# Linear attention, greedy routing and two feed-forward layers: chunk scans two ahead, fixed weights split during the search

### What does this kernel compute?

```python
# attention: batch 4, 8 heads, 768 tokens, head_dim 48
for t in range(S):
    state = alpha[:, :, t, :, None] * state + einsum('bhd,bhe->bhde', k[:, :, t], v[:, :, t])
    y[:, :, t] = einsum('bhd,bhde->bhe', q[:, :, t], state)
# routing: 3072 tokens of width 384, 8 experts of 384 tokens each, in order of -(x @ w_gate)
for idx in argsort(-(x @ w_gate).flatten()):
    tok, e = idx // E, idx % E
    if assigned[tok] >= 0 or counts[e] >= cap: continue
    assigned[tok] = e; counts[e] += 1
out[mask_e] = relu(x[mask_e] @ w1[e]) @ w2[e]          # w1: 384x1024, w2: 1024x384
# last layer: w_in 384x2048, w_out 2048x384
h = relu(x @ w_in); out = (h * h) @ w_out
```

### What does the change do?

VectorE scans chunk c+2 while chunk c is worked on (it was c+1), with three buffers for `rest`; the order in a chunk is backward scan, both masks, forward scan, state. The state scaling goes from GpSimd to ScalarE, as four multiplications with a column as the factor. The fixed weights are no longer split during the attention. Three pieces are loaded before the last batch, nine after the attention, into memory that the attention has left. ScalarE makes the high part; TensorE forms the low part in a bank, as identity times raw plus minus identity times `hi`, in 24 jobs of 512 columns: four before the first search, two after each odd answer of its eight steps, four behind the answer that numbers the slots. ScalarE copies them out. GpSimd no longer splits anything. (TensorE waits for all low parts before it transposes the first tokens.)

```diff
...
         ident = sb("ident", [P, P], fp32)
+        minus = sb("minus", [P, P], f32r)
         from_on = sb("from_on", [P, P], bf16)
...
             v_sb = sb("v_sb", [C, NC, DM], fp32, early)
-            rest = sb("rest", [R, 2, NP * G], fp32, early)
+            rest = sb("rest", [R, 3, NP * G], fp32, early)
             fwd = sb("fwd", [R, 2, NP * G], fp32, early)
...
             causal = sb("causal", [C, C], fp32, early)
+        with ExitStack() as between:
+            sb("over_w1_hi", [P, DB * F1], fp32, between)
+            staged = sb("staged", [P, 3 * SLOTS, PIECE], fp32, between)
         w1_hi = sb("w1_hi", [P, DB * F1], f32r)
...
         h_ps = bank[3:6]
+        low_ps = (bank[0], bank[1], bank[3], bank[4])
         route_ps = bank[7]
...
         s_fix = sem("s_fix")
+        s_low = sem("s_low")
+        s_stage = [sem(f"s_stage{i}") for i in range(PC_FIX)]
...
-        FIX_AT = {2 + n * (NT - 5) // (PC_FIX - 1): n for n in range(PC_FIX)}
-
-        def fixed_at(b, c):
-
-            return FIX_AT.get(b * NC + c)
-
-        assert len(FIX_AT) == PC_FIX and PC_FIX % SLOTS == 0 and PC_EXP % SLOTS == 0 and PC_EXP == 6
+        def stage(n):
+
+            if n < SLOTS:
+                return raw[:, n, :]
+            return staged[:, n - SLOTS, :]
+
+        assert PC_FIX == 4 * SLOTS and PC_FIX % SLOTS == 0 and PC_EXP % SLOTS == 0 and PC_EXP == 6
...
-                need(sp, s_whi, n - SLOTS + 1)
-                need(sp, s_fix, n - SLOTS + 1)
                 src, at = (w_in, n) if n < PC_IN else (w_out, n - PC_IN)
                 flat = src.rearrange("p a n -> p (a n)")
-                sp.dma_start(raw[:, n % SLOTS, :], flat[:, at * PIECE:(at + 1) * PIECE]).then_inc(s_raw[n % SLOTS], 16)
+                sp.dma_start(stage(n), flat[:, at * PIECE:(at + 1) * PIECE]).then_inc(s_stage[n], 16)
...
                     store_rows(b, c)
-                    n = fixed_at(b, c - 1) if c else fixed_at(b - 1, NC - 1)
-                    if n is not None and n + SLOTS < PC_FIX:
-                        load_fixed(n + SLOTS)
-
-            for n in range(SLOTS):
+
+            for b in range(B):
+                if b == B - 1:
+                    for n in range(SLOTS):
+                        load_fixed(n)
+                turn(b)
+            for n in range(SLOTS, PC_FIX):
                 load_fixed(n)
-            for b in range(B):
-                turn(b)
-
...
                     flat = (w1, w2)[n % 2][bass.ds(e, 1)].rearrange("o p a n -> (o p) (a n)")
-                    need(sp, s_whi, PC_FIX + PC_EXP * r + n - SLOTS + 1)
+                    need(sp, s_whi, 1 + PC_FIX + PC_EXP * r + n - SLOTS + 1)
                     if isinstance(r, int) and r == 0 and n < SLOTS:
-                        need(sp, s_fix, PC_FIX - SLOTS + n + 1)
+                        need(sp, s_fix, 2 * (n + 1))
                     else:
...
                 need(pool, s_rest, b * NC + c + 1)
-                gp.tensor_tensor(k_sb[:, c], k_sb[:, c], by_pair(rest[:, c % 2])[:, :, 1:G], ALU.mult).then_inc(s_k, 1)
-
-            def next_state(b, c):
-
-                need(pool, s_t, b * KV + c + 1)
-                need(pool, s_y, b * NC + c)
-                gp.tensor_tensor(state[:, (c + 1) % 2], state_t[:],
-                                 by_pair(rest[:, (c + 1) % 2])[:, :, 0:1].to_broadcast([R, NP, R]), ALU.mult
-                                 ).then_inc(s_state, 1)
-
-            def low_fixed(n):
-
-                need(pool, s_whi, n + 1)
-                hi, lo = piece_of(n)
-                gp.tensor_tensor(lo, raw[:, n % SLOTS, :], hi.bitcast(fp32), ALU.subtract).then_inc(s_fix, 1)
+                gp.tensor_tensor(k_sb[:, c], k_sb[:, c], by_pair(rest[:, c % 3])[:, :, 1:G], ALU.mult).then_inc(s_k, 1)
...
                         scale_q(nb, n)
-                    if c < KV:
-                        next_state(b, c)
-                    if fixed_at(b, c) is not None:
-                        low_fixed(fixed_at(b, c))
...
-                need(act, s_raw[n % SLOTS], 16 * (n // SLOTS + 1))
-                sc.copy(piece_of(n)[0], raw[:, n % SLOTS, :]).then_inc(s_whi, 1)
+                need(act, s_stage[n], 16)
+                sc.copy(piece_of(n)[0], stage(n)).then_inc(s_whi, 1)
+
+            def low_fixed(n):
+
+                for half in range(2):
+                    job = 2 * n + half
+                    need(act, s_low, job + 1)
+                    cols = slice(half * PIECE // 2, (half + 1) * PIECE // 2)
+                    sc.copy(piece_of(n)[1][:, cols], low_ps[job % 4][:]).then_inc(s_fix, 1)
...
                         xt_ps[:].rearrange("t (p h r) -> t p h r", p=NP, h=HH)[:, :, :, 0:D]).then_inc(s_xr, 1)
+
+            def next_state(b, c):
+
+                need(act, s_t, b * KV + c + 1)
+                need(act, s_y, b * NC + c)
+                need(act, s_rest, b * NC + c + 2)
+                for p in range(NP):
+                    last = sc.mul(state[:, (c + 1) % 2, p], state_t[:, p], rest[:, (c + 1) % 3, p * G:p * G + 1])
+                last.then_inc(s_state, 1)
...
                         rows(b, c - 1)
-                    if fixed_at(b, c) is not None:
-                        high_fixed(fixed_at(b, c))
+                    if c < KV:
+                        next_state(b, c)
...
             rows(B - 1, NC - 1)
+            act.wait_ge(s_cst, CST0 + 8)
+            sc.mul(minus[:], ident[:], -1.0).then_inc(s_whi, 1)
+            for n in range(PC_FIX + 1):
+                if n < PC_FIX:
+                    high_fixed(n)
+                if n > 0:
+                    low_fixed(n - 1)
...
-                need(act, s_raw[n % SLOTS], (PC_FIX // SLOTS + n // SLOTS + 1) * 16 + r * (16 * PC_EXP // SLOTS))
+                need(act, s_raw[n % SLOTS], (n // SLOTS + 1) * 16 + r * (16 * PC_EXP // SLOTS))
                 sc.copy(exp_piece_of(n)[0], raw[:, n % SLOTS, :]).then_inc(s_whi, 1)
...
                     need(dve, s_in[c], IN * (b + 1))
-                need(dve, s_k, b * NC + c)
-                V.tensor_tensor_scan(rest[:, c % 2, ::-1], a_sb[:, c, ::-1], one_at_gap[:, ::-1], 0.0, ALU.mult, ALU.add
+                need(dve, s_k, b * NC + c - 2)
+                need(dve, s_state, b * KV + (c - 2 if c < 3 else c - 3))
+                V.tensor_tensor_scan(rest[:, c % 3, ::-1], a_sb[:, c, ::-1], one_at_gap[:, ::-1], 0.0, ALU.mult, ALU.add
                                      ).then_inc(s_rest, 1)
                 need(dve, s_rest, b * NC + c + 1)
-                V.reciprocal(inv_at[:, 0:NP * G:G], rest[:, c % 2, 0:NP * G:G]).then_inc(s_inv, 1)
+                V.reciprocal(inv_at[:, 0:NP * G:G], rest[:, c % 3, 0:NP * G:G]).then_inc(s_inv, 1)
...
                 need(dve, s_inv, b * NC + c + 1)
+                need(dve, s_q, b * NC + c - 1)
                 V.tensor_tensor_scan(fwd[:, c % 2], a_sb[:, c], inv_at[:, 1:1 + NP * G], inv_at[:, 0:1], ALU.mult, ALU.add
...
                 for c in range(NC):
-                    more = c < NC - 1 or not last
-                    nb, n = (b, c + 1) if c < NC - 1 else (b + 1, 0)
+                    more = c < NC - 2 or not last
+                    nb, n = (b, c + 2) if c < NC - 2 else (b + 1, c + 2 - NC)
                     if more:
                         scan_rest(nb, n)
-                        scan_start(nb, n)
                     mask(b, c, 0)
                     mask(b, c, 1)
+                    if more:
+                        scan_start(nb, n)
                     if c < KV:
...
             scan_start(0, 0)
+            scan_rest(0, 1)
+            scan_start(0, 1)
             dve.wait_ge(s_cst, CST0 + 8)
...
-                need(dve, s_whi, r * PC_EXP + PC_FIX + n + 1)
+                need(dve, s_whi, r * PC_EXP + PC_FIX + n + 2)
                 hi, lo = exp_piece_of(n)
...
+            def low_fixed(first, end):
+
+                for job in range(first, end):
+                    n, half = job // 2, job % 2
+                    cols = slice(half * PIECE // 2, (half + 1) * PIECE // 2)
+                    need(pe, s_whi, n + 2)
+                    need(pe, s_fix, job - 3)
+                    T.matmul(low_ps[job % 4][:], ident[:], stage(n)[:, cols], start=True, stop=False)
+                    T.matmul(low_ps[job % 4][:], minus[:], piece_of(n)[0][:, cols], start=False, stop=True).then_inc(s_low, 1)
+
+            pe.wait_ge(s_prob, HH * NT)
+            pe.wait_ge(s_t, B * KV)
+            low_fixed(0, 4)
             for h in range(HANDS):
                 serve(0, h)
+                if h < 2 * STEPS and h % 2 == 1:
+                    low_fixed(h + 3, h + 5)
+                elif h == 2 * STEPS + 1:
+                    low_fixed(h + 3, h + 7)
+                    assert h + 7 == 2 * PC_FIX
+            pe.wait_ge(s_fix, 2 * PC_FIX)
             token_columns(0)
-            pe.wait_ge(s_fix, PC_FIX)
             with pe.Fori(0, E - 2) as r:
...
```

### What does the profiler show before the change?

How to read it: one execution, slowest core, us unless ns; L and a number is a source line. 1 busy time by engine, 2 the same in 40 slices (tenths; PEclk the granted TensorE clock), 3 DMA queues, 4 the chain that set the end, 5 groups by cost and what they waited for, 6 DMA issues and landing times.

```text
span 894.5 us, 18262 instructions
## 1 busy us (share of the span) xinstructions
PE 813.1 (91%) x6632; PEld 775.6 (87%) x6632; DVE 567.2 (63%) x1128; ACT 286.5 (32%) x525; POOL 345.0 (39%) x299
## 2 busy tenths in 40 slices
PE   5898989422999999999999999999999999999995
PEld 4787878422999999999999999999999999999995
DVE  7799899676657566755766585668566752533210
ACT  2232333103123513441253225222613352353332
POOL 9899899102014402530252035113401440341233
PEclk9999899755999999999999999999999999999998
DMA  6986661004002300320121013002300230230000
GB/s 185 263 257 185 187 188 58 27 7 162 1 2 80 111 4 0 110 83 0 68 78 47 0 70 97 26 0 70 97 26 0 87 107 1 71 98 27 1 1 26
DMA packets 28295, 65.09 MB, mean 73 GB/s; under 512 B 5216, under 2 KB 11360, under 8 KB 28256
## 3 DMA queue, kind: packets, MB, share of 16 engines
q1 hardware_dynamic: 25184, 55.12, 20.3%
q0 software_dynamic: 3072, 9.44, 3.3%
HBM read 55.10 MB, written 9.44 MB: 72 GB/s over the span
## 4 chain that ended last, share of the span: by engine, by line
PE 69%; DVE 10%; POOL 8%; issue 6%; SPq 3%; DMA 2%; ACT 1%; DVEq 0%; POOLq 0%; ACTq 0%
PE bank L1014 15%; PE bank L1016 14%; PE bank L1015 13%; PE bank L1091 7%; PE bank L1092 6%; PE bank L1093 6%; PE bank L976 4%; POOL state L436 2%; POOL k_sb L430 1%; POOL q_sb L426 1%; SPq L330 1%; POOL wo_lo L444 1%; PE bank L1024 1%; POOL h_lo L490 1%; PE bank L942 1%
## 5 line engine op out<-in xcount | busy, mean ns | idle before, releaser
L490 POOL TENSOR_TENSOR h_lo<-sq_h,h_hi 128x384 fp32r<-128x384 f32 x128 | 141.7, 1107 | 439.0 <-ACT h_hi L587 439.0
L857 DVE SCALAR_TENSOR_TENSOR sq_h<-bank,relu_h 128x384 f32<-128x384 f32 x128 | 71.3, 557 | 132.8 <-ACT relu_h L582 127.7
L1014 PE MATMUL bank<-x_hi,wi_hi 128*128 128x384 f32 x384 | 132.1, 344 | 0.4 <-DVE x_lo L851 0.4
L1091 PE MATMUL bank<-wo_hi,h_hi 128*128 128x384 f32 x384 | 131.6, 343 | 0.7
L1016 PE MATMUL bank<-x_hi,wi_lo 128*128 128x384 f32 x384 | 129.6, 337 | 0.0
L1092 PE MATMUL bank<-wo_lo,h_hi 128*128 128x384 f32 x384 | 129.5, 337 | 0.0
L1093 PE MATMUL bank<-wo_hi,h_lo 128*128 128x384 f32 x384 | 129.3, 337 | 0.0
L1015 PE MATMUL bank<-x_lo,wi_hi 128*128 128x384 f32 x384 | 128.7, 335 | 0.0
L587 ACT CAST h_hi<-sq_h 128x384 fp32r<-128x384 f32 x128 | 65.7, 513 | 148.7 <-DVE sq_h L857 148.7
L582 ACT ACTIVATE relu_h<-bank 128x384 f32<-128x384 f32 x128 | 62.8, 491 | 93.3 <-PE bank L1016 92.3
L574 ACT ACTIVATE h_hi<-bank 128x384 fp32r<-128x384 f32 x64 | 31.5, 492 | 158.2 <-PE bank L1016 158.2
(11 more groups left out here) (158 smaller groups left out, 1600.6 us busy)
## 6 DMA issues: line engine op xcount, KB each, us to landing
raw<-in_w SPq DMA_DIRECT2D x48, 512.0 KB, 3.9
a_sb<-in_alpha SPq DMA_DIRECT2D x48, 96.8 KB, 2.7
k_sb<-in_k SPq DMA_DIRECT2D x48, 96.0 KB, 2.7
q_sb<-in_q SPq DMA_DIRECT2D x48, 96.0 KB, 2.8
v_sb<-in_v SPq DMA_DIRECT2D x24, 192.0 KB, 3.3
x_rows<-x_row SPq DMA_DIRECT2D x24, 192.0 KB, 2.7
raw<-in_w_in SPq DMA_DIRECT2D x6, 512.0 KB, 6.3
raw<-in_w_out SPq DMA_DIRECT2D x6, 512.0 KB, 4.5
```

Of the source, the lines that this page charges most:

```text
L490: gp.tensor_tensor(h_lo[:, (FB1 + m) % NB, :], sq_h[:, m % 2, :], h_hi[:, (FB1 + m) % NB, :].bitcast(fp32), ALU.subtract).then_inc(s_sqlo, 1)
L857: V.scalar_tensor_tensor(sq_h[:, m % 2, :], h_ps[(DB + FB1 + m) % NB][:, 0:CAP], 0.0, relu_h[:, m % 2, :], ALU.max, ALU.mult).then_inc(s_f ...
L1014: T.matmul(ps, w_hi, m_hi_, start=start, stop=False)
L1091: T.matmul(ps, h_hi[:, o, toks], wo_hi[:, cols], start=(m == 0), stop=False)
```

### How long did it take before?

| | before |
|---|---|
| median of 3 runs | 894.15 us |
| profiled execution: time, span | 896.27 us, 894.5 us |
| attention | start to about 165 us |
| first search and fetch | about 166 to 222 us |
| PE busy | 813.1 us (91%) |
| DVE busy | 567.2 us (63%) |
| ACT busy | 286.5 us (32%) |
| POOL busy | 345.0 us (39%) |
| mean granted TensorE clock | 0.959 |

### What was expected?

GpSimd was taken to pace the attention, with VectorE close behind and TensorE the next limit. From 894.15 us: minus 17.6 (attention), plus 1.5 (start), plus 6 (search), minus 4 (clock) gave 880.0 us, range 870 to 890.

### What happened to the run time?

Change in run time: -1.2%.

| | before | after |
|---|---|---|
| median | 893.89 us (893.33 to 894.48, 4 runs) | 883.62 us (882.08 to 885.00, 4 runs) |
| ratio, 95% interval | | 0.9884 (0.9868 to 0.9900) |
| profiled execution: time, span | 896.27 us, 894.5 us | 883.41 us, 881.2 us |
| PE busy | 813.1 us (91%) | 835.2 us (95%) |
| POOL busy | 345.0 us (39%) | 265.4 us (30%) |

The change took 10.3 us off.

What follows compares the result with a forecast made beforehand.

Steps and rivals of the forecast that it cites:

- first term: Attention: 22 chunks, each 0.8 us shorter, give back 17.6 us.
- second and fourth: Start: scanning chunk 2 before the first masks costs about 1.5 us; search and first products: higher TensorE clock saves about 4 us.
- TensorE becomes the next limit of the attention at about 5.7 us a chunk: Attention: with GpSimd down to two products a chunk, TensorE limits; 6.50 us a chunk falls to 5.7.
- Scanning chunk 2 before the first masks costs 1.5 us: Start of the attention: chunk 2's scan ahead of the first masks adds about 1.5 us.
- The scan order and the state on ScalarE were counted as part of what makes room on GpSimd: Attention: subtraction and state scaling leave GpSimd, masks go between the scans; GpSimd falls to two products a chunk.
- The jobs lengthen the search by 6 us: First search: TensorE's 24 jobs, 2.8 us a pair, partly hidden behind VectorE's comparisons, add 6 us in all.
- The clock stays at 2.4 GHz in the search and gives back 4 us: Search: with the jobs TensorE mostly keeps 2.4 GHz, shortening the counts and first products by about 4 us.
- The strongest way to a slower kernel: Search at 1.2 GHz: job pairs take 5.5 us, eight steps wait about 3 us; near 903 us; slower by over 0.2%: 0.07.

### Why was the prediction right?

The time was forecast at 880.0 us, range 870 to 890, and came out at 883.62. The direction and the main cause held. In the pair of traces the attention gave 22.0 us (17.6 forecast), the later start took 4.2 (1.5), the longer search 5.6 (6), and the way from the token numbers to the end gave 1.1 (4, for the clock). The errors of the first term and of the second and fourth pull opposite ways, so that the sum came this close is in part luck.

The main cause of the measured outcome is that the fixed weights' subtraction left GpSimd in the attention. With this move alone, and the old order of scans and the old place of the state scaling, the kernel took 878.96 us, 15.8 us less than the kernel before, timed beside it at 894.71; with all of the change but this move, the kernel took 889.35 us (ScalarE's cast of a weight piece ahead of the state scaling; 902.07 us with it behind), 5.0 us less than the kernel before, timed beside it at 894.39. The two gains don't add: together they give 10.3 us. Once the subtraction is gone, TensorE sets 5.56 us a chunk with either order, and the new scan order and place of the state scaling cost 4.7 us instead of gaining any. That the subtraction held the attention up can be read in the kernel before, in its chain of waits (start us, us, what), which runs through GpSimd here:

```profile
96.13 1.92 POOL state L436
98.06 2.31 POOL wo_lo L444
100.37 1.15 POOL k_sb L430
...
102.39 1.19 POOL q_sb L426
103.58 1.83 POOL state L436
```

Here wo_lo is the subtraction. The loads of the weight pieces and ScalarE's casts left the attention with it, and no run moved them alone; in this stretch they are not on the chain.

Point by point, each step with what it measured:

- *TensorE becomes the next limit of the attention at about 5.7 us a chunk.* Right: TensorE is busy for 20.00 of 20 us, and a chunk takes 5.56 us. Over the whole attention, from the first state update to the last columns, the trace went from 148.4 us (16.37 to 164.75) to 126.4 (20.53 to 146.94), 22.0 less where 17.6 was forecast. The average of 6.50 us over chunks 3 to 23 was set against 5.7, but the same average is 5.45 us after (21.26 to 130.2 for 20 chunks), since the last chunk of each batch has fewer products. So the forecast set a mean with short chunks in it against the length of a full one. Within the 6.50 there are also losses that are not GpSimd's work: one chunk took 9.74 us (backward scans at 34.50 and 44.24 us), in which ScalarE had waited 6.30 us for the DMA of a store of rows while the DMA engines were 94% busy, and the granted clock was 0.83 from 80 to 100 us. The profiled execution of before was 2.4 us slower than its median.
- *Scanning chunk 2 before the first masks costs 1.5 us.* Undersized. The scan waited 2.20 us for the load of chunk 2, and the first mask went from 13.97 to 17.54 us, 3.6 late. TensorE idled for 1.97 us and then ran its next products at the lower clock (0.83 granted from 20 to 40 us; the eight products of the state took 2.05 us and later 1.04), a loss the forecast had left out: against the kernel with the split alone moved it makes 3.1 us. With the first masks put back ahead of that scan the kernel took 881.87 us, 1.75 less, with new gaps of 1.15 and 1.31 us in the two chunks that follow.
- *The scan order and the state on ScalarE were counted as part of what makes room on GpSimd.* This is the step that failed in the reasoning, though not in the forecast: GpSimd without the subtraction, but with the state, has 5.2 us of work a chunk (2.1 for k, 1.2 for q, 1.9 for the state), which already fits under TensorE's 5.56. With the state back on GpSimd and the old scan order, but without the subtraction, TensorE had no gap from 20 to 140 us and the kernel took 878.96 us, 4.7 less than the whole change. The sum could be read off the timeline of before, whose chunks without a subtraction took 5.16 us.
- *The jobs lengthen the search by 6 us.* Right: 5.6 us in the trace, and without the jobs the kernel took 878.43 us, 5.2 less. Early steps went from 3.17 to 3.50 us, late ones from 2.41 to 3.50, because the late comparisons of 0.75 us hide less of the 2.3 us of a pair of jobs. The four jobs ahead of the first count add 1.0 us: it came 9.3 us behind the last columns, in the kernel before 8.3.
- *The clock stays at 2.4 GHz in the search and gives back 4 us.* Right on the level (1.00 granted from 160 to 180 us, 0.50 before), oversized in worth. The counts on the chain of a late step went from 0.82 to 0.61 us, which the 5.6 us already contain, and from the first transpose to the end only 0.6 us were gained against before, 1.4 against the kernel that leaves out TensorE's jobs. TensorE had been quiet from 192.7 us until the tokens came at 204.2, and the clock was low again there (0.72 granted from 200 to 220 us in after). The page of the Trainium skill, TensorE: Matmul & The Clock Gate, section "What's actually happening", describes the two levels and the return of the lower one when the array is idle; the trace agrees.

The strongest way to a slower kernel, a search at 1.2 GHz, was not seen: only the first job and part of the second ran at that level (2.05 and 1.28 us for two instructions that later take 0.86).

### What carries over to other kernels?

When several edits relieve the same engine, ask for each what limits the stage once the others are in: here one edit brought it to TensorE's pace, and the rest only had costs left (878.96 us for one part alone, 883.62 for all). Work moved into an engine's waits is free only up to the length of the wait it fills (with comparisons of 1.94 us a pair of jobs of 2.3 us made a step 0.33 us longer, with those of 0.75 us 1.09). And looking further ahead in a pipeline costs a later start, here by the wait for the load of one more chunk and by the lower clock that TensorE fell to in it.

### What did the runs show of the hardware?

The times of VectorE's scans with two inputs and of GpSimd's products fit engines that took turns, not two that slowed each other evenly. In the kernel before, the forward scan took 1.57 us in chunks without a subtraction and 3.89 with one. Its timelines of VectorE and GpSimd:

```profile
97.57 3.89 DVE L628 TENSOR_TENSOR_SCAN fwd<-a_sb,inv_at 112x516 f32<-112x516 f32 x1
```

```profile
98.02 2.35 POOL L444 TENSOR_TENSOR wo_lo<-raw,wo_hi 128x1024 fp32r<-128x1024 f32 x1
100.33 2.11 POOL L430 TENSOR_TENSOR k_sb<-k_sb,rest 112x512 f32<-112x512 f32 x1
```

The scan began at 97.57 us, while GpSimd scaled the state until 98.05; the subtraction took its usual 2.35 us (to 100.37), and the scan ended at 101.46, 1.1 us later, which is about its own length undisturbed (1.28 us in after). So it looks as if the scan, though it had been waiting longer, went behind GpSimd's next instruction. The masks, whose first input is in a bank, took 1.29 us for the pair whatever GpSimd did. The page of the Trainium skill, SBUF — State Buffer, section "Who interferes with whom", states that a VectorE instruction with two inputs in SBUF contends with a GpSimd instruction that reads SBUF, and that the contention is an exclusive lock. The turns in these traces agree; that a waiting VectorE instruction can lose to GpSimd's next one (3.89 us for the scan) is what was not expected.

On TensorE at the 2.4 GHz level, one job of 512 columns, identity times a float32 piece (two instructions) and minus identity times an fp32r piece (one), took 1.09 us with the next behind it. On the chain 0.86 us of it go to the float32 pair and 0.23 us to the fp32r product, 3.7 to 1; this division goes by ends that the profile models.
